# Another order of a slot's work on four engines, and accumulator banks given by estimate, in a fused attention and MLP kernel

## The edit

In a slot, TensorE's order becomes early jobs, scores of tile s+2, late jobs, transposes of tile s-2 (before: early jobs, transposes, late jobs, scores). ScalarE's exponential comes first in its slot; then it reads the early jobs, then the late jobs, and only then makes pt_hi of tile s-2; the first tile of a head is cast one slot later (t = 3), between the early and the late jobs. VectorE makes pt_lo of tile s-3 instead of s-2, behind all jobs of its slot. The two pv jobs of a head are planned in slots t = 3 and 4 instead of 2 and 3, and the dense jobs of a batch may begin one slot later. The bank of a job is the one that an estimate, in slots, says comes free first, where before it was the one whose last job had ended longest ago.

```diff
--- before.py
+++ after.py
@@ -217,7 +217,7 @@
                 yield ("w34", i, e), 3
         for b in range(B - 1):
             for job in dense_jobs(b):
-                yield job, SLOTS * (b + 1) + 5 + job[2]
+                yield job, SLOTS * (b + 1) + 6 + job[2]
 
     def make_plan():
 
@@ -230,9 +230,9 @@
             spare = min(spare, 0.3) + ROOM_US[min(max(s, 0) // SLOTS, B - 1)]
             spare -= TURN_US if 0 <= s - 2 < TILES else 0.0
             spare -= SCORE_US if 0 <= s + 2 < TILES else 0.0
-            if t in (2, 3) and 1 <= h <= HEADS:
-                early.append((("pv", h - 1, t - 2), 0, 1))
-                done_at[("pv", h - 1, t - 2)] = s
+            if t in (3, 4) and 1 <= h <= HEADS:
+                early.append((("pv", h - 1, t - 3), 0, 1))
+                done_at[("pv", h - 1, t - 3)] = s
                 spare -= STEP_US["pv"]
             while stream:
                 job, since_slot = stream[0]
@@ -260,19 +260,18 @@
 
     def give_banks():
 
-        pieces = [piece for s in plan for part in plan[s] for piece in part]
-        pieces += [(job, 0, STEPS[job[0]]) for job in TAIL]
-        given, used, order, open_jobs = {}, [0, 0], [0, 1], {}
-        for job, first, end in pieces:
+        given, used, free_at, open_jobs = {}, [0, 0], [0.0, 0.0], {}
+        free_after = {"pv": (0.7, 0.7), "a": (0.45, 1.0), "u": (0.45, 1.0), "b": (0.8, 1.35), "w3t": (0.9, 1.4), "w34": (0.9, 1.4)}
+        pieces = [(s, part, piece) for s in plan for part in range(2) for piece in plan[s][part]]
+        pieces += [(LAST + 1 + n, 1, (job, 0, STEPS[job[0]])) for n, job in enumerate(TAIL)]
+        for s, part, (job, first, end) in pieces:
             if first == 0:
-                bank = next(n for n in order if n not in open_jobs.values())
+                bank = min((n for n in range(2) if n not in open_jobs.values()), key=lambda n: free_at[n])
                 used[bank] += 1
                 given[job] = (bank, used[bank])
                 open_jobs[job] = bank
             if end == STEPS[job[0]]:
-                bank = open_jobs.pop(job)
-                order.remove(bank)
-                order.append(bank)
+                free_at[open_jobs.pop(job)] = s + free_after[job[0]][part]
         return given
 
     turn_of = give_banks()
@@ -583,12 +582,12 @@
         for s, (early, late) in plan.items():
             for job, first, end in early:
                 pe_piece(pe, job, first, end)
+            if tile_there(s + 2):
+                pe_scores(pe, s + 2)
+            for job, first, end in late:
+                pe_piece(pe, job, first, end)
             if tile_there(s - 2):
                 pe_transpose(pe, s - 2)
-            for job, first, end in late:
-                pe_piece(pe, job, first, end)
-            if tile_there(s + 2):
-                pe_scores(pe, s + 2)
 
     def pe_tail(pe):
         for job in TAIL:
@@ -692,16 +691,16 @@
         act_split_qk(act, 1)
         for s in plan:
             h, t = divmod(s, NT)
-            late_pv = [job for job in ended(s, 0) if job[0] == "pv" and t == 2]
-            for job in ended(s, 0):
-                if job not in late_pv:
-                    act_job(act, job)
-            if tile_there(s - 2):
-                act_pt_hi(act, s - 2)
             if tile_there(s + 1):
                 act_exp(act, s + 1)
-            for job in late_pv:
+            for job in ended(s, 0):
                 act_job(act, job)
+            if t == 3 and tile_there(s - 3):
+                act_pt_hi(act, s - 3)
+            for job in ended(s, 1):
+                act_job(act, job)
+            if t != 2 and tile_there(s - 2):
+                act_pt_hi(act, s - 2)
             for job in ended(s - 1, 1) + ended(s, 0):
                 if job[0] == "b":
                     act_ab_hi(act, job)
@@ -720,8 +719,6 @@
                 hi, _, raw = w_piece(n)
                 act.wait_ge(w_landed[n // 2], 16)
                 nc.scalar.copy(hi, raw).then_inc(w_hi_made, 1)
-            for job in ended(s, 1):
-                act_job(act, job)
 
     def wi_piece(tensors, n):
 
@@ -855,14 +852,10 @@
                 dve_threshold(dve, s + 1)
             if tile_there(s):
                 dve_inverse(dve, s)
-            late_pv = [job for job in ended(s, 0) if job[0] == "pv" and t == 2]
             for job in ended(s, 0):
-                if job not in late_pv:
-                    dve_job(dve, job)
-            if tile_there(s - 2):
-                dve_pt_lo(dve, s - 2)
-            for job in late_pv:
                 dve_job(dve, job)
+            if tile_there(s - 3):
+                dve_pt_lo(dve, s - 3)
             if s >= 0 and t == 1 and h + 2 < HEADS:
                 dve_turn_qk(dve, h + 2)
             if s in WO_SLOTS:
```

## The computation

```python
# attention, per head: q, k, v are 576 x 64
scores = (1 / sqrt(64)) * q @ k.T
thresh = max(scores, axis=-1) - tau
scores = where(scores >= thresh, scores, -1e9)
attn = exp(scores - max(scores)); attn = attn / (sum(attn) + 1e-9)
x = attn @ v                       # heads side by side: x is 2304 x 512
# first dense block                  w1, w2: 512 x 1024, w3: 1024 x 1024, w_out: 1024 x 512
u = (((x @ w1) * (x @ w2)) @ w3) @ w_out
# second dense block                 w_in: 512 x 2048, w_out: 2048 x 512
h = u @ w_in
out = (h * sigmoid(h)) @ w_out
```

## Where the time went without the edit

| | before |
|---|---|
| median of 3 runs (lowest to highest) | 1148.06 us (1147.28 to 1150.0) |
| the profiled execution's own time, and its span | 1149.84 us, 1148.1 us |
| TensorE busy in the span | 1052.4 us (92%) |
| VectorE, ScalarE, GpSimd busy | 576.7, 506.0, 537.8 us |
| slots (attention, planned jobs) | up to about 690 us |
| tail and second dense block | from about 690 us on |
| TensorE waits for VectorE's pt_lo ahead of transposes | 7.8 us, 9 times |
| TensorE waits for VectorE's mask (prob) ahead of scores | 12.1 us, 9 times |
| TensorE waits at the start for the first keys by DMA | 18.3 us, 2 times |

### Profiler output for the unedited kernel

The page is one execution under the profiler, slowest core; times in us unless marked ns, Lnnn a source line. Parts: engine busy times, 40 slices in busy tenths (PEclk is TensorE's granted clock), DMA queues, the critical chain, the costliest instruction groups (busy, mean ns, idle before and its releaser), DMA issues.

```text
span 1148.1 us, 21482 instructions
## 1 busy us (share of the span) xinstructions
PE 1052.4 (92%) x7360; PEld 990.2 (86%) x7360; DVE 576.7 (50%) x1508; ACT 506.0 (44%) x1223; POOL 537.8 (47%) x837
## 2 busy tenths in 40 slices
PE   2888877998998999899989999999999999999998
PEld 1778866998888988889988889989898898998997
DVE  3777777786776877667867431161121121121221
ACT  3565666565555655565655442232241241231320
POOL 4465577665565655556645421282241331332421
PEclk9999997999999999999999999999999999999999
DMA  8533333323232333223231030411001001001000
GB/s 233 135 81 79 82 84 69 69 50 83 43 66 62 61 66 64 53 64 70 53 69 28 16 153 21 159 47 37 11 27 37 9 27 37 9 27 37 0 19 19
DMA packets 126292, 67.68 MB, mean 59 GB/s; under 512 B 101376, under 2 KB 110080, under 8 KB 125696
## 3 DMA queue, kind: packets, MB, share of 16 engines
q1 hardware_dynamic: 126208, 66.61, 23.1%
HBM read 38.27 MB, written 9.44 MB: 42 GB/s over the span
## 4 chain that ended last, share of the span: by engine, by line
PE 78%; issue 7%; ACT 6%; DVE 4%; DMA 2%; POOL 1%; SPq 1%; ACTq 0%; DVEq 0%; POOLq 0%
PE sc_ps L986 16%; PE acc_ps L519 13%; PE acc_ps L534 9%; PE tr_ps L1003 9%; PE trem_ps L1003 9%; PE acc_ps L502 7%; PE tr_ps L486 5%; PE sc_ps L471 5%; PE acc_ps L558 3%; DMA q_st<-k_st 1%; PE trem_ps L488 1%; DVE x_f L823 1%; ACT pv_tmp L660 1%; DVE row_max L780 1%; ACT prob L625 1%
## 5 line engine op out<-in xcount | busy, mean ns | idle before, releaser
L902 POOL TENSOR_SCALAR prob<-prob,row_inv,p_add 128x576 f32<-128x576 f32 (+1 forms) x160 | 131.6, 822 | 200.4 <-DVE row_inv L806 200.0
L1059 POOL TENSOR_TENSOR g_lo<-gate,g_hi 128x256 fp32r<-128x256 f32 x144 | 107.5, 749 | 245.2 <-ACT g_hi L1028 245.1
L519 PE MATMUL acc_ps<-x_hi,w_hi 128*128 128x288 f32 x512 | 159.7, 312 | 12.8 <-DVE x_f L823 10.3
L1019 ACT ACTIVATE sig<-sc_ps 128x256 f32<-128x256 f32 x144 | 55.1, 383 | 256.9 <-PE sc_ps L986 256.9
L986 PE MATMUL sc_ps<-u_hi,wi_hi 128*128 128x256 f32 x576 | 162.1, 281 | 1.3 <-DVE gate L1037 1.3
L986 PE MATMUL sc_ps<-u_lo,wi_hi 128*128 128x256 f32 x576 | 161.7, 281 | 0.0
L986 PE MATMUL sc_ps<-u_hi,wi_lo 128*128 128x256 f32 x576 | 161.4, 280 | 0.0
L519 PE MATMUL acc_ps<-x_hi,w_lo 128*128 128x288 f32 x512 | 151.8, 296 | 0.0
L519 PE MATMUL acc_ps<-x_lo,w_hi 128*128 128x288 f32 x512 | 151.8, 296 | 0.0
L471 PE MATMUL sc_ps<-k_st,q_st 128*128 128x288 f32 x640 | 119.4, 311 | 30.3 <-DMA k_st<-k_st 18.3
L793 DVE SCALAR_TENSOR_TENSOR prob<-sc_ps,thr,prob 128x576 f32<-128x576 f32 (+1 forms) x160 | 129.0, 806 | 35.9 <-ACT prob L625 35.1
(11 more groups left out here) (95 smaller groups left out, 2555.6 us busy)
## 6 DMA issues: line engine op xcount, KB each, us to landing
q_st<-k_st SPq DMA_DIRECT2D x64, 144.0 KB, 2.3
k_st<-k_st SPq DMA_DIRECT2D x64, 144.0 KB, 2.5
qk_blk<-in_q_dram SPq DMA_DIRECT2D x64, 72.0 KB, 2.4
qk_blk<-in_k_dram SPq DMA_DIRECT2D x64, 72.0 KB, 2.5
u_dram<-u_sb SPq DMA_DIRECT2D x32, 144.0 KB, 1.8
u_raw<-u_dram SPq DMA_DIRECT2D x9, 512.0 KB, 3.7
out_dram<-o_sb SPq DMA_DIRECT2D x18, 256.0 KB, 2.0
v_raw<-in_v_dram SPq DMA_DIRECT2D x32, 128.0 KB, 2.4
```

The lines of the kernel that those rows point to most:

```text
L519: last = nc.tensor.matmul(acc[:, 0:HALF], w[:, kt, m * P:(m + 1) * P], x[:, kt, cols], start=(kt == 0 and w is hi and x is x_hi), stop=(kt ...
L902: nc.gpsimd.tensor_scalar(p, p, row_inv[0:m, s % 2:s % 2 + 1], p_add[0:m, :], ALU.mult, ALU.add).then_inc(normed, 1)
L1059: nc.gpsimd.tensor_tensor(g_lo[:, m, :], gate[:, m % 2, :], g_hi[:, m, :].bitcast(F32), ALU.subtract).then_inc(g_lo_made, 1)
```

## Forecast, written ahead of the run

TensorE was taken as nearly the bound, so only its idle time could be won: 24 (x_f) + 5 (pt_lo) - 11 (new chain) - 2 (later starts and ends) = 16 us won, giving 1132 us, 1114 to 1151 for 8 in 10.

## Timing with the edit

Run time went up by 1.3%.

The changed kernel takes 1164.82 us (median of 4 runs, 1163.27 to 1165.91) against 1149.03 us for the kernel before (4 runs). The ratio is 1.0134 with a 95% interval of 1.0107 to 1.016: slower by 1.3%, some 16 us, where 1132 us was forecast.

The account below looks back on a forecast made before the run.

Parts of the forecast that it names:

- TensorE is nearly the bound and only its idle time can be won: Slot loop up to about 690 us: TensorE busy 91.5 of 100 us, other engines below 73; none of its work removed.
- Most of TensorE's idle time is waits for a bank that x_f has not freed, and two thirds of them should go, 24 us: First matmuls of jobs, 400 to 500 us: 36.1 us of waits for acc_ps banks, of which 24 us should go.
- The low part has a slot more, so TensorE's waits for it should mostly go, 5 us won: TensorE's waits for pt_lo, 7.8 us: should mostly go because pt_lo has a slot more, 5 us won.
- A new chain in the slot with t = 3, charged with 11 us: Slot t = 3: pv, pv_tmp, delayed cast, pt_lo, transposes, about 1.9 us; 0.35 us lost in each of 32 heads.
- Later starts and ends, 2 us: Work starting and ending a slot later: perhaps 2 us lost.
- The sum: Whole kernel: 24 + 5 - 11 - 2 = 16 us won, giving 1132 us.
- The way to the other side: All 160 slots: late casts delay exponential, mask and scores, 0.2 us each, 32 us, giving 1164 us; slower at 0.24.

## Looking back

### Why the prediction was wrong

The main cause of the slower time is a wait that the new order makes: VectorE's low part (pt_lo) now stands in its queue behind an addition (x_f) on which it does not depend, and TensorE's transposes wait for the low part. With the low part moved ahead of that addition in one slot of five, and nothing else, the kernel took 1143.3 us instead of 1164.8; the kernel before took 1148 to 1151.

**TensorE is nearly the bound and only its idle time can be won: right for the stage with dense jobs, wrong for the whole.** The forecast read the slot loop from 400 to 500 us, where TensorE is busy 91.5%. In the first 45 of 160 tiles it is busy for 146.9 of 200.2 us in the kernel before, and the chain of work that ends last goes through ScalarE and VectorE there as well. That stage lost 21.3 us. With the new order from slot 45 on alone the kernel took 1143.7 us; with the new order up to slot 45 alone it took 1176.2 us. The forecast had no term for this stage.

**Most of TensorE's idle time is waits for a bank that x_f has not freed, and two thirds of them should go, 24 us: the first half wrong over the span, the second right and too small.** From 200 to 600 us these waits are 26.9 of the 29.8 us in which TensorE idles, but up to tile 45 they are 6.3 of 53.3 us, and over the span 38.3 of 95.7 us. The 38.3 us are now 0.8 us. The new order of work did that, with pv_tmp ahead of the cast and pv a slot later; which of the two was not separated. The choice of banks had no part in it: with the old rule put back x_f waits are 0.6 us. Counted over the jobs as planned, both rules give pv jobs the same treatment. They differ only for pairs of w3t jobs, four of which the estimate puts one behind the other into the same bank: both banks are estimated free at the same moment, and the tie goes to bank 0, whichever was used last. With the old rule put back the kernel took 1165.5 us, the same as with the estimate.

**The low part has a slot more, so TensorE's waits for it should mostly go, 5 us won: this step failed, and it is the main cause of the outcome.** They rose from 7.8 to 38.8 us. The slot more is only there if VectorE gets to the low part early, and the change puts it behind all jobs of its slot. In the slot with t = 4 the last of these is the x_f of the second pv job. It waits for ScalarE's pv_tmp, which now stands behind the exponential and, in the first stage, behind other casts. So the transposes of that slot wait for a chain on which the low part does not depend. In one such slot pt_hi was finished at 198.68 us and pt_lo started at 201.47 us. TensorE's idle time in this place is 23.8 us (9.1 in the first 45 tiles, 14.7 after them), 3.6 us in the kernel before. With pt_lo moved ahead of the jobs in the slots with t = 4 alone, and nothing else, it is zero, and the kernel took 1143.3 us instead of 1164.8. From tile 60 to tile 159 that kernel takes 365.0 us instead of 377.7, and its waits for pt_lo there are 3.2 us instead of 15.3. Moving the exponential behind pv_tmp in the slots with t = 3 and 4 gave 1147.1 us.

Even without this wait the kernel stays 11 us above the forecast; by its trace 13.9 us of the first stage's loss remain.

**A new chain in the slot with t = 3, charged with 11 us: right in total.** The chain is pv, pv_tmp, the delayed cast, pt_lo, transposes; TensorE idles 10.4 us ahead of these transposes. The even charge of 0.35 us a head was not right: the first 9 heads take 6.6 us, the other 23 only 3.8 us, so that the total is partly luck. The forecast found the one slot in which the low part truly depends on the pv job and missed the next one, where it only stands behind it.

**Later starts and ends, 2 us: too small.** Behind the last tile 5.7 us are lost. A kernel with the later start of the dense jobs but the old order from slot 45 on lost 1.3 us there, which points to the new order at the end of the slots for most of the 5.7 us; no run takes it away there alone.

**The sum.** By waits, 37.5 us are won on x_f and 31.0 us lost on pt_lo. Waits for w3t_lo and w_lo, the mask, GpSimd's norm and the first keys bring 17.6 us more, and the rest falls by 5 us, so that TensorE's idle time over the span grows from 95.7 to 101.6 us. Its busy time grows too, from 1052.4 to 1062.5 us, with the same 7360 matmuls. A part of that is the clock. Up to 240 us it was granted 0.95 and 0.89 in the two stretches, 1.00 and 0.92 before. In the changed kernel it fell after stretches in which TensorE had idled, as from 170 us on:

```profile
170.00:180.00 10.00, 6.45 (x50) 5.76 (x49) 7.67 (x21) 7.16 (x19) 8.85 (x14) 0.99 0.63 161
180.00:190.00 10.00, 6.12 (x35) 4.88 (x33) 7.54 (x22) 7.22 (x18) 6.23 (x12) 0.84 0.18 45
190.00:200.00 10.00, 8.21 (x40) 7.34 (x40) 6.34 (x21) 5.97 (x14) 8.65 (x14) 0.66 0.40 75
```

After two stretches at 6.45 and 6.12 us busy of 10, the third does 40 matmuls in 8.21 us busy, partly at 1.2 GHz, where the first did 50 in 6.45 us at a granted clock of 0.99. Over the span the mean granted clock is 0.979 against 0.984, which is (1 - 0.979) x 1164.1 / 0.5 = 49 us at the lower level against 37 us. At half speed these 12 us more cost at most 6 us. The Trainium skill, "TensorE: Matmul & The Clock Gate", section Terms, prices a throttled time in the same way, as that time times the share of pulses held back; here the estimate is 12 x 0.5 = 6 us. So in these two traces the clock is at most 6 of the 16 us. Whether it only follows from the idle time is not shown: with pt_lo moved ahead of the jobs in slots with t = 4 the mean clock was 0.984 in the profiled execution, but 0.978 to 0.984 over eight executions (the changed kernel 0.975 to 0.982, the kernel before 0.981 to 0.988).

**The way to the other side.** As the strongest way to a slower kernel the forecast named 1164 us. The time is right by luck, as the path is another. It had casts and exponentials, late in all 160 slots, hold up the mask and thereby the scores. The waits of the scores for the mask grew only from 12.1 to 14.5 us. The in-order queues of ScalarE and VectorE were the cause, as it said, but through the low part, and mostly in one slot of five (23.8 of the 41.8 us that TensorE idles before transposes).

Open: why 10 to 14 us of the first stage stay lost with the low part or the exponential moved, and why the kernel with the new order up to slot 45 alone lost another 8 us between tiles 45 and 60.

### What to carry to other kernels

When an instruction is moved in an in-order queue, list what now stands ahead of it and what each of these waits for. "A slot more of slack" holds only if nothing ahead of it waits for a late producer: here one read-out behind a job it did not depend on cost 21 us, and the rest of the new order was worth 5 us. And price a change of order in each stage by that stage's own rows. A loop that wins where TensorE is filled can lose in a stage where it is not; the two can then be joined, each order in its own stage, which took 1143.7 us here. That together with the low part moved ahead was not run.

### What was not expected of the hardware

- The tile-by-tile lag repeats closely where two kernels share an order. Two kernels that share the order of their first 45 slots, but not the later ones, had lags of 20.6 and 20.5 us at tile 45; the kernel with the old order up to there had 0.1 us. At the end of the program single traces are less sure: the kernel with the exponential moved ends 7.7 us ahead by its trace and 0.9 us ahead by the medians.
- In the changed kernel the granted clock fell after stretches in which TensorE idled. At a granted clock of 0.66 TensorE did 40 matmuls in 8.21 us busy, 0.205 us each; at full clock (230 to 240 us) it did 76 in 9.79 us, 0.129 us each.
- Taking one wait away can bring another of the same length: without the 10.9 us of waits for w3t_lo, TensorE waited 8.7 instead of 2.5 us for w_lo and 44.2 instead of 38.8 us for pt_lo, and the time stayed.
